# Moving the down weights' sums in a fused attention and mixer kernel, and two low parts in VectorE's order

## What was changed

The down product's load of set 0 moves from gap 0 to gap 2 of the channel stage and its store to gap 3, set 1 to gaps 4 and 5, set 2 to gap 6 and a store behind the part of M5; GpSimd's order follows. In the up stage the loads and stores of sets 3, 4 and 5, and the spill of batch 3, stand at new places between the loads of weight parts. The high and low part of B11 for round 1 are made earlier (beside M6), for which the sum T2 reads B11 from three separate tiles, and the low part of B22 is made one product later, after the next part's.

```diff
--- before.py
+++ after.py
@@ -634,6 +634,8 @@
                 e, use = fall_quads_use(pair)
                 if pair == 0:
                     sp.wait_ge(tok_split, 2)
+                elif pair == 3:
+                    sp.wait_ge(tok2_ready, D_TILES * BATCH)
                 after(sp, fall_quads_stored[e], 16 * (use - 1))
                 sp.dma_start(fall_quads[e][:, :, :], w_ch2[pair].rearrange("m k p n -> p (m k) n")
                              ).then_inc(fall_quads_loaded[e], 16)
@@ -689,14 +691,14 @@
             for j in range(HALVES - 1):
                 store_squares(j)
                 load_block_rows(j)
-                if j in (2, 4, 6):
-                    store_fall_quads(j // 2 - 1)
-                elif j in (0, 3, 5):
-                    load_fall_quads(j // 2)
                 if j < C_PAIRS:
                     store_quads(j)
                 if j + 1 < C_PAIRS:
                     load_quads(j + 1)
+                if j in (2, 4, 6):
+                    load_fall_quads(j // 2 - 1)
+                elif j in (3, 5):
+                    store_fall_quads(j // 2 - 1)
             sp.wait_ge(channel_ready, 2 * D_TILES)
             load_product(0, 0, M1)
             sp.wait_ge(channel_ready, BATCH * D_TILES)
@@ -706,17 +708,17 @@
             load_block_rows(HALVES - 1)
             for m in (M4, M5):
                 load_product(0, 0, m)
+            store_fall_quads(2)
             spill(2)
             load_product(0, 0, M3)
             for m in (M1, M2, M6):
                 load_product(0, 1, m)
             sp.wait_ge(tok2_ready, D_TILES * BATCH)
             sp.wait_ge(fall_quads_stored[0], 48)
-            load_fall_quads(3)
-            load_fall_quads(4)
             for m in (M7, M4, M5, M3):
                 load_product(0, 1, m)
-            spill(3)
+                if m == M4:
+                    load_fall_quads(3)
 
             def store_quarter(s, m, m_half, n):
 
@@ -768,11 +770,17 @@
                 for g in range(0 if s else 2, C_PAIRS):
                     for m in M_ORDER:
                         load_product(s, g, m)
-                        if (s, g) == (0, 2) and m in (M6, M4):
-                            store_fall_quads(3 if m == M6 else 4)
-                        if (s, g, m) == (0, 3, M2):
+                        if (s, g, m) == (0, 2, M2):
+                            spill(3)
+                        elif (s, g, m) == (0, 2, M7):
+                            store_fall_quads(3)
+                        elif (s, g, m) == (0, 2, M3):
+                            load_fall_quads(4)
+                        elif (s, g, m) == (0, 3, M6):
+                            store_fall_quads(4)
+                        elif (s, g, m) == (0, 3, M4):
                             load_fall_quads(5)
-                        if (s, g, m) == (0, 3, M3):
+                        elif (s, g, m) == (0, 4, M2):
                             store_fall_quads(5)
                         if (s, g, m) == (1, 0, M4):
                             store_quarter(0, M5, 1, 1)
@@ -886,9 +894,9 @@
 
             for pair in range(C_PAIRS):
                 sum_rise_quads(pair)
-                if pair in (0, 3, 5):
-                    sum_fall_quads(pair // 2)
-            for pair in range(3, C_PAIRS):
+                if pair in (3, 5):
+                    sum_fall_quads(pair // 2 - 1)
+            for pair in range(2, C_PAIRS):
                 sum_fall_quads(pair)
 
 
@@ -1136,8 +1144,10 @@
                             copy_first_fall(s, step // 2)
                         if m != M3:
                             seven_to_hi(s, M_ORDER[M_ORDER.index(m) + 1], step)
-                        if s == 0 and m == M5 and step < 4:
-                            block_to_hi(1, (B11, B21, T2, T3)[step])
+                        if s == 0 and m == M6 and step == 0:
+                            block_to_hi(1, B11)
+                        if s == 0 and m == M5 and step < 3:
+                            block_to_hi(1, (B21, T2, T3)[step])
                         if s == 0 and m == M3 and step >= 4:
                             block_to_hi(1, (T4, T1)[step - 4])
 
@@ -1360,7 +1370,9 @@
                                                   ALU.subtract)
                 elif e == T2:
                     dve.wait_ge(block_sums_made, 5)
-                    total = dve.tensor_tensor(whole, block_raw[T3][:, :, :], block_raw[B11][:, :, :], ALU.add)
+                    for k in range(K_PAIRS):
+                        total = dve.tensor_tensor(block_raw[T2][:, k, :], block_raw[T3][:, k, :], b11_raw[k][:, :],
+                                                  ALU.add)
                 elif e == T4:
                     dve.wait_ge(part_read, fall_part(0, M4, D_PAIRS - 1, 1) + 1)
                     dve.wait_ge(block_sums_made, 6)
@@ -1644,6 +1656,8 @@
             def rise(s, g, steps):
                 for m in steps:
                     part_to_lo(part_of(s, g, m) + 3)
+                    if (s, g, m) == (1, 0, M6):
+                        last_block_to_lo()
                     if m not in (M1, M2):
                         add_product(s, g, m)
                     if g > 0 and m == M2:
@@ -1659,7 +1673,6 @@
                         block_to_lo(1, T4)
                     elif (s, g) == (1, 0) and m == M2:
                         block_to_lo(1, T1)
-                        last_block_to_lo()
 
             def fall(s):
                 for g in range(4, C_PAIRS):
@@ -1675,7 +1688,7 @@
                             add_fallen(s, m, step // 2)
                         if s == 0 and m == M4 and step in (1, 3):
                             sum_next_blocks((T3, T2)[step // 2])
-                        elif s == 0 and m == M5 and step == 5:
+                        elif s == 0 and m == M6 and step == 2:
                             block_to_lo(1, B11)
                         elif s == 0 and m == M3 and step == 1:
                             sum_next_blocks(T4)
```

## What the kernel has to compute

```python
attn = softmax(cap * tanh(q @ k.T / 8 / cap)); x = attn @ v      # 4 batches, 12 heads, 448 x 64
# first mixer, x is (4, 448, 768)
theta = x @ w_theta
y = w_tok_r @ (x * cos(theta)) + w_tok_i @ (x * sin(theta))
u = x + y
x = u + relu(u @ w_ch)                                           # "channel stage"
# second mixer
h = relu(x.T @ w_tok1) @ w_tok2                                  # "tokens"
u = x + h.T
out = u + relu(u @ w_ch1) @ w_ch2                                # up: 768 -> 1536, down: 1536 -> 768
```

## Where the time went without the edit

| | |
|---|---|
| median of 3 runs | 823.54 us (819.87 to 824.76) |
| profiled execution | 824.09 us, span 822.3 us, mean granted clock 0.996 |
| TensorE busy | 808.9 us (98%) |
| VectorE busy | 657.8 us (80%) |
| ScalarE busy | 456.0 us (55%) |
| GpSimd busy | 143.4 us (17%) |
| DMA | 119.79 MB, mean 146 GB/s |

### Profiler output for the unedited kernel

The page is one execution under the profiler, slowest core; times in us unless marked ns, Lnnn a source line. Parts: engine busy times, 40 slices in busy tenths (PEclk is TensorE's granted clock), DMA queues, the critical chain, the costliest instruction groups (busy, mean ns, idle before and its releaser), DMA issues.

```text
span 822.3 us, 13135 instructions
## 1 busy us (share of the span) xinstructions
PE 808.9 (98%) x4852; PEld 695.0 (85%) x4852; DVE 657.8 (80%) x1058; ACT 456.0 (55%) x687; POOL 143.4 (17%) x108
## 2 busy tenths in 40 slices
PE   9999999999999999999899999999999999999998
PEld 6555555589999999999799999889999989999997
DVE  5899999989977675865365669698879998879885
ACT  6999999947665454812112215244646744457551
POOL 0245656322000000025313300330000000000000
PEclk9999999999999999999899999999999999999999
DMA  7557765344321221326776654675366455443443
GB/s 173 156 140 180 191 162 134 95 111 118 97 68 46 61 67 39 116 87 194 212 239 218 194 170 148 211 241 154 106 214 209 140 172 174 146 143 106 143 118 133
DMA packets 103295, 119.79 MB, mean 146 GB/s; under 512 B 38880, under 2 KB 100928, under 8 KB 103232
## 3 DMA queue, kind: packets, MB, share of 16 engines
q1 hardware_dynamic: 103008, 118.73, 49.5%
q10 hardware_dynamic: 224, 0.23, 0.1%
HBM read 89.96 MB, written 28.96 MB: 145 GB/s over the span
## 4 chain that ended last, share of the span: by engine, by line
PE 76%; DVE 13%; DMA 4%; issue 3%; ACT 3%; SPq 1%; POOL 0%; DVEq 0%; POOLq 0%; ACTq 0%
PE psum L1703 19%; PE psum L1705 19%; PE psum L1704 19%; PE psum L1759 9%; PE psum L1715 5%; PE psum L1786 2%; DVE part_lo L1397 2%; PE psum L1717 2%; DVE seven_lo L1447 2%; DMA quad_scratch<-quads 1%; DMA block_scratch<-block_turned 1%; DVE block_lo L1389 1%; ACT ring L911 1%; DMA part_raw<-quad_scratch 1%; DMA part_raw<-fall_quad_scratch 1%
## 5 line engine op out<-in xcount | busy, mean ns | idle before, releaser
L1013 ACT ACTIVATE part_hi<-part_raw 128x384 fp32r<-128x384 f32 x168 | 83.9, 517 | 65.2 <-DMA part_raw<-fall_quad_scratch 33.7
L1397 DVE TENSOR_TENSOR part_lo<-part_raw,part_hi 128x384 fp32r<-128x384 f32 x168 | 95.1, 568 | 24.7 <-ACT part_hi L1013 24.6
L1703 PE MATMUL psum<-block_hi,part_hi 128*128 128x448 f32 x252 | 91.8, 364 | 3.6 <-DVE part_lo L1397 3.6
L1703 PE MATMUL psum<-seven_hi,part_hi 128*128 128x448 f32 x252 | 91.2, 362 | 0.7 <-DVE seven_lo L1447 0.7
L1705 PE MATMUL psum<-seven_hi,part_lo 128*128 128x448 f32 x252 | 91.5, 363 | 0.0
L1705 PE MATMUL psum<-block_hi,part_lo 128*128 128x448 f32 x252 | 91.3, 362 | 0.0
L1704 PE MATMUL psum<-seven_lo,part_hi 128*128 128x448 f32 x252 | 91.1, 362 | 0.0
L1704 PE MATMUL psum<-block_lo,part_hi 128*128 128x448 f32 x252 | 90.8, 360 | 0.0
L1759 PE MATMUL psum<-ring,values 128*32 128x448 f32 x768 | 81.4, 542 | 0.4 <-issue 0.4
L911 ACT ACTIVATE ring<-psum,score_scale 128x1344 f32<-128x1344 f32 (+1 forms) x48 | 75.3, 1569 | 8.8 <-PE psum L1717 5.9
L914 ACT ACTIVATE ring<-ring,cap_col 128x1344 f32<-128x1344 f32 (+1 forms) x48 | 77.2, 1608 | 1.6
(11 more groups left out here) (184 smaller groups left out, 2167.3 us busy)
## 6 DMA issues: line engine op xcount, KB each, us to landing
part_raw<-moe_w_ch SPq DMA_DIRECT2D x72, 192.0 KB, 2.4
kq_raw<-kq_t SPq DMA_DIRECT2D x47, 224.0 KB, 3.8
part_raw<-quad_scratch SPq DMA_DIRECT2D x48, 192.0 KB, 2.4
part_raw<-fall_quad_scratch SPq DMA_DIRECT2D x48, 192.0 KB, 2.4
values<-v SPq DMA_DIRECT2D x48, 112.0 KB, 3.4
inverse_rows<-inverse_scratch SPq DMA_DIRECT2D x12, 448.0 KB, 6.4
rows_scratch<-turned SPq DMA_DIRECT2D x112, 48.0 KB, 1.7
x_rows<-rows_scratch SPq DMA_DIRECT2D x28, 192.0 KB, 2.4
```

Source lines behind the costliest of these rows:

```text
L1013: act.activation(part_hi[SLOTS[q]][:, :], part_raw[SLOTS[q]][:, :], ACT.Copy).then_inc(part_hi_made, 1)
L1397: dve.tensor_tensor(part_lo[slot][:, :], part_raw[slot][:, :], part_hi[slot][:, :].bitcast(F32), ALU.subtract).then_inc(part_lo_made, 1)
L1703: pe.matmul(out, left[0], right[0], start=start, stop=False)
```

## Expected

TensorE was taken to set the pace, so only closing its gaps pays: 5.9 + 2 + 0.7 = 8.6 us, less 0.5, gave 823.5 - 8.1 = 815.4; predicted 815.2 us, range 811.5 to 820.5.

## Measured

About level: a run takes 0.36% less time than it did.

The kernel after takes 819.83 us (median of 13 runs, 818.76 to 822.70) against 823.48 us before (13 runs, 818.94 to 825.46): a ratio of 0.9964, 95% interval 0.9947 to 0.9981. It is 3.65 us faster by the medians, where 8.3 us were forecast. The profiled execution took 819.77 us with a span of 817.6 us, TensorE busy for 806.3 us (99%) at a mean granted clock of 1.0.

The account below looks back on a forecast made before the run.

Parts of the forecast that it names:

- The wait in the channel stage: At 398 us TensorE waits 2.95 us for the hidden rows' low part; squares start near 383 us, removing the wait.
- The half clock behind it: Channel stage until 407 us: matmuls at granted clock 0.5, about 6 us for 3 us of work, should go too.
- the channel stage's term: Channel stage, near 398 to 407 us: wait of 2.95 us and the half clock after it both go, gain 5.9 us.
- The old gaps of the up stage: From 528 to 536 us TensorE loses 0.90, 0.25 and 1.45 us; spacing out down-weight loads returns 2 of 2.6 us.
- Less 0.5 us for small new waits: Deduction of 0.5 us from the summed gains of 8.6 us, for small new waits.
- the way to the other side: Queue stands still for down sums after too short a distance, weight parts come late: 826 us; slower by over 1% 0.04.
- the rival: Queue stands still for down sums, TensorE falls to half clock in a new gap, first gain lost to other transfers: 826 us.
- The low parts: VectorE, TensorE's wait at 675 us: B22's low part moved behind, B11's earlier, returns about 0.7 of 0.97 us.

## Looking back

### Why the prediction was right in its direction and wrong in its size

**The main cause.** The change gains in one place and gives much of it back in another. The gain is the channel stage. In the kernel before, a load of 768 KB stood there ahead of a store on whose landing the queue waits, the turned squares went out late, and TensorE waited 2.95 us and then took 6.0 us for 3.0 us of matmuls at half clock. With only the channel stage's loads and stores moved the kernel took 819.24 us against 824.00 before; with everything else moved and these left in place it took 826.01. The loss is the up stage. There the change puts the stores of down weight sums 4 and 5 so close behind their loads that the issuing queue stands still for GpSimd, 15.3 us in two waits, and the weight parts behind it come late. Between the same two matmuls, with nothing but these two stores put later, the up stage took 3.73 us less, and the kernel 815.66 us (ratio 0.9903 against the whole change's 0.9964).

**The wait in the channel stage: right.** The forecast was that the squares go out near 383 us instead of 386.43 and that the wait of 2.95 us is gone. They went out at 381.35 us, and it is gone. The store ahead of them held the queue for 4.9 us, not the 7 us estimated from the mean rate.

**The half clock behind it: right in the mechanism, too large for most runs.** The forecast took the 3 us that the half clock cost in one profiled execution for its cost in every one. For that execution the term was right: 5.9 us forecast for wait and clock, 6.1 us gained between the two profiled executions. But the 21 runs of the kernel before that were made beside the experiments had a mean clock of 0.996 in eight, 0.997 in two, 0.998 in nine and 1.0 in two: on average 0.0027 short, where the 6.84 us at half clock of the profiled execution, the last 0.9 us of the wait among them, make 0.0042. By these figures the clock cost 3.0 x 0.0027 / 0.0042 = 1.9 us on average, an estimate, and the channel stage's term is 2.95 + 1.9 = 4.9 us instead of 5.9. With only the channel stage's part the kernel was 4.8 us faster by the medians, though at least one of its nine runs had waits of its own. The Trainium skill, page "TensorE: Matmul & The Clock Gate", section "What's actually happening", says that the clock of the array takes one of two levels, 1.2 or 2.4 GHz. The trace of the kernel before agrees, with a granted clock of 0.50 until 407 us and 1.00 behind it.

**The old gaps of the up stage: right as far as it went.** The forecast was 2 of the 2.6 us from 528 to 536 us. All were closed: the windows there hold 4.00 of 4.00 us of matmuls. With the two stores later, so that no new gap hides it, the up stage took 79.53 us against 82.62 before, 3.1 us less.

**"Less 0.5 us for small new waits": this is the step that failed.** The sum put 0.5 us for all waits that the new places would make. They cost 1.24, 0.34 and 1.17 us of visible idle time, and 3.73 us of the up stage against the same kernel with the two stores later, over seven times the term. The distance had been seen: three weight parts, 5.4 us, against some 9 us of load and sums for set 4. But it was priced only as the way to the other side, and not in the sum, although on these figures alone the queue had to stand still for 3.6 us. It was worse than that. From the issue of the load to that of the store it took 11.9 us for set 4 (530.24 to 542.18) and 11.4 us for set 5 (544.20 to 555.63), and the queue stood still for 7.0 and 8.4 us of them. Set 5 had four parts between load and store and stood still the longer: the queue was late by then and issued its four parts within 2.4 us (544.86 to 547.24) instead of one every 1.8 us, so they bridged less of the time. With 12.6 and 14.1 us from load to store it did not stand still at all. The part of the rival in which TensorE falls to half clock in a new gap did not come: the clock stayed at 1.00.

**The low parts: wrong in sign.** The forecast gave 0.7 of 0.97 us back at 675 us for putting B22's low part behind a weight part and making B11's high and low part earlier. The wait there went only from 0.97 to 0.70 us. At their new place, 609 to 616 us, the high part of B11 (1.31 us on ScalarE) held VectorE up by 1.00 us, and the low part (1.55 us) followed when VectorE was already behind. The sum in three pieces cost little, 1.68 us instead of 1.55. With this part taken out the down products and the second round's start took 0.85 us less, and the kernel 818.11 us; the interval of its ratio to before (0.9914 to 0.9957) overlaps the whole change's, so that the cost rests on one trace of each. The error was to treat VectorE's order as a sum of lengths to one wait, and not to ask how late VectorE already was where the work was moved to, and what the high part does to ScalarE's order.

With the terms as measured: 4.9 - 0.6 (the up stage: 3.1 back, 3.7 lost) - 1.5 (of which 0.66 us stay unexplained) = 2.8 us, against 3.65 us by the medians and 0.0036 x 823.5 = 3.0 us by the ratio.

### What to carry to other kernels

When one queue issues everything in order, price each wait in it by itself: the distance between a load and the store that needs its sums, counted in the time of the work between them, against the whole round trip of landing and summing, here 11.4 to 11.9 us. If it is short, the queue stands still, the transfers behind it are late, and the next such distance shrinks because a late queue issues its parts in a bunch. Putting two stores four parts later each was worth 3.7 us of the up stage here. A wait ahead of a half clock stretch is worth more than its length, but its price has to be taken from many runs. Before moving vector work, look whether its engine, and the one that feeds it, is already behind at the new place.

### What the runs showed of the hardware that was not expected

- The half clock is not the same in every execution of one kernel. Before, the mean clock was 0.996 in eight of 21 runs, which took 824.7 us on average, and 1.0 in two, which took 821.1 us: 3.6 us apart. With only the channel stage's loads and stores moved, which takes the wait away, it was 1.0 in all nine runs.
- VectorE's low parts and GpSimd's sums slow each other. In the kernel after, six low parts of 128x448, only two of them beside GpSimd's sums, took 4.95 us; in the profiled run with the channel stage's part alone the same six, all beside sums, took 7.80 us (median of one 1.43 us, against 0.62), the sums 1.28 us each against 1.01 alone, and TensorE lost 3.9 us in its channel stage. The Trainium skill, page "SBUF — State Buffer", section "Who interferes with whom", says that a VectorE instruction with two SBUF inputs contends with a GpSimd instruction that reads SBUF, that the shared ports are an exclusive lock, and that the order of issue decides who blocks. The trace agrees: low parts and sums went one for one, a low part every 1.30 us (7.80 / 6) and a sum every 1.36 us (447.33, 448.69, 450.05).
